# P times V one round later, ahead of the scores, in an attention stage that shares TensorE with its own turnings

**Profile.** One profiled execution on the slowest core, in us unless ns is written; L12 is line 12 of the kernel. 1 busy time (PEld: TensorE's weight loads), 2 busy tenths in 40 slices (PEclk: granted clock), 3 DMA queues, 4 the chain that ended last, 5 costly groups with the idle time before them and its releaser, 6 DMA issues.

```text
span 1068.9 us, 23724 instructions
## 1 busy us (share of the span) xinstructions
PE 1053.7 (99%) x8896; PEld 907.6 (85%) x8896; DVE 572.5 (54%) x1236; ACT 518.1 (48%) x961; POOL 382.2 (36%) x471
## 2 busy tenths in 40 slices
PE   6999999999999999999999999999999999999998
PEld 4777777777799888888888888898988888888887
DVE  6888888889734335335435455634533533533311
ACT  5788887878744334424333444532422423332322
POOL 2444444444532543533443444221212122222222
PEclk9999999999999999999999999999999999999999
DMA  6767685758586965866767787864565373565361
GB/s 168 212 194 208 187 232 180 216 184 239 202 291 251 344 243 214 313 241 244 290 236 260 268 326 258 293 224 160 196 228 207 140 283 143 203 208 196 99 216 61
DMA packets 82022, 236.72 MB, mean 221 GB/s; under 512 B 7440, under 2 KB 11536, under 8 KB 79888
## 3 DMA queue, kind: packets, MB, share of 16 engines
q1 hardware_dynamic: 81472, 234.97, 64.2%
q10 hardware_dynamic: 464, 0.59, 0.2%
HBM read 187.83 MB, written 47.71 MB: 220 GB/s over the span
## 4 chain that ended last, share of the span: by engine, by line
PE 95%; issue 1%; DVE 1%; ACT 1%; DMA 1%; ACTq 0%; POOL 0%; POOLq 0%; DVEq 0%
PE h_ps L699 30%; PE y_ps L749 19%; PE y_ps L753 19%; PE turned L667 8%; PE scores L648 6%; PE turned L628 6%; PE h_ps L726 4%; PE scores L642 1%; DVE probs L1024 1%; PE turned L621 1%; PE turned L632 1%; DMA x_raw<-kT_dram 1%; DVE probs L1033 0%; ACT probsT L866 0%; ACT expo L849 0%
## 5 line engine op out<-in xcount | busy, mean ns | idle before, releaser
L597 POOL TENSOR_TENSOR g_lo<-g,g_hi 128x512 fp32r<-128x512 f32 (+1 forms) x160 | 187.0, 1191 | 509.8 <-ACT g_hi L953 509.8
L699 PEld LDWEIGHTS h_ps<-x_ops,slot 128*128 128x128 f32 x2688 | 339.0, 191 | 11.5
L699 PE MATMUL h_ps<-x_ops,slot 128*128 128x256 f32 x2688 | 342.0, 282 | 0.0
L849 ACT ACTIVATE expo<-probs,neg_max 128x576 f32<-128x576 f32 x144 | 109.3, 776 | 40.6 <-DVE probs L1024 39.3
L1024 DVE TENSOR_SCALAR_CACHE_REDUCE probs<-scores,consts 128x576 f32<-128x576 f32 x144 | 112.4, 814 | 16.1 <-PE scores L648 14.5
L749 PE MATMUL y_ps<-g_hi,wout_hi 128*128 128x512 f32 (+1 forms) x320 | 119.4, 373 | 0.8 <-POOL g_lo L597 0.8
L749 PE MATMUL y_ps<-g_hi,wout_lo 128*128 128x512 f32 (+1 forms) x320 | 119.2, 373 | 0.0
L749 PE MATMUL y_ps<-g_lo,wout_hi 128*128 128x512 f32 (+1 forms) x320 | 118.9, 372 | 0.0
L667 PEld LDWEIGHTS turned<-v_nat,probsT 128*64 128x64 f32 x2624 | 85.0, 137 | 34.5 <-issue 22.0
L753 PE MATMUL y_ps<-wout_hi,g_hi 128*128 128x512 f32 x288 | 114.2, 397 | 0.0
L1033 DVE SCALAR_TENSOR_TENSOR probs<-probs,thresh,expo 128x576 f32<-128x576 f32 x144 | 112.5, 817 | 3.1 <-ACT expo L849 1.3
(11 more groups left out here) (90 smaller groups left out, 1389.8 us busy)
## 6 DMA issues: line engine op xcount, KB each, us to landing
slot<-ws SPq DMA_DIRECT2D x80, 1024.0 KB, 5.3
slot<-ws SPq DMA_DIRECT2D x64, 768.0 KB, 7.0
ws<-slot SPq DMA_DIRECT2D x16, 1024.0 KB, 5.2
ws<-prep SPq DMA_DIRECT2D x16, 1024.0 KB, 9.2
v_nat<-v_dram SPq DMA_DIRECT2D x16, 520.0 KB, 5.3
w_block<-w_in_dram SPq DMA_DIRECT2D x32, 256.0 KB, 5.5
wout_raw<-w_out_dram SPq DMA_DIRECT2D x32, 256.0 KB, 4.9
t_sum<-kT_dram SPq DMA_DIRECT2D x32, 144.0 KB, 4.4
```

Source lines behind the costliest of these rows:

```text
L597: pool.tensor_tensor(g_lo[:, q % 2, fi, 0:width], g[:, fi, 0:width], g_hi[:, q % 2, fi, 0:width].bitcast(F32), ALU.subtract).then_inc(g_lo ...
L699: last = pe.matmul(h_ps[:, bank, 0:HALF_T], slot[:, q % 3, wp, a, kb * P:(kb + 1) * P], x_ops[:, b, xp, kb * HALF_T:(kb + 1) * HALF_T], st ...
L849: act.activation(expo[:, side], probs_at(w, 0, SEQ), ACT.Exp, bias=neg_max[:, side:side + 1], scale=-1.0).then_inc(exp_done, 1)
```

**Starting point.**

| | before |
|---|---|
| time, median of 3 runs | 1071.37 us (1071.13 to 1071.38) |
| the profiled execution: time, span | 1070.78 us, 1068.9 us |
| granted TensorE clock, whole span | 1.00 |
| PE, DVE, ACT, POOL busy, whole span | 1053.7, 572.5, 518.1, 382.2 us |
| PE, DVE, ACT, POOL busy from 60 to 240 us (attention) | 178.91, 158.14, 145.50, 81.38 us of 180.00 |
| PE busy from 280 us to the end (feed-forward) | 783.31 us of 789.00 |
| idle of ACT ahead of the exponentials, 60 to 240 us | 21.1 us, 20.4 of it behind DVE L1024 |
| weight loads of L667 that came behind ACT's copy, 60 to 240 us | 1.9 us in 5 waits |

**Reference program.**

```python
# q, k, v: 4 batches x 8 heads x 576 x 64, f32; tau = 0.02
scores = scale * np.matmul(q, k.transpose(0, 1, 3, 2))
thresh = np.max(scores, axis=-1, keepdims=True) - tau
scores = np.where(scores >= thresh, scores, -1000000000.0)
scores = scores - np.max(scores, axis=-1, keepdims=True)
attn = np.exp(scores)
attn = attn / (np.sum(attn, axis=-1, keepdims=True) + 1e-09)
out = np.matmul(attn, v)
# then, on 2304 tokens x 512, two feed-forward layers with 2048 hidden:
h = x @ w_in;  x = (h * np.clip(h + 3.0, 0.0, 6.0) / 6.0) @ w_out
h = x @ w2_in; x = (h - np.tanh(h)) @ w2_out
```

**Change tried.** In every round but the first of a head pair, TensorE multiplies by V the units that were turned one round earlier, and does so behind the turnings of this round and in front of its scores. Round 0 multiplies the last two full units of the pair before, round 1 its tail unit. As `turned_a` and `turned_b` are no longer known to be copied when a round begins, the first turning of a round waits until both units of the round before lie in `probsT`. VectorE takes the output one round later, and what is left of the last pair is multiplied behind the last round. The work of every engine is otherwise what it was.

```diff
+        def multiplied_in(r, first):
+
+            if r == 0:
+                return () if first else (-3, -2)
+            return turned_in(r - 1, first)
...
             def pair(i, par, first, last):
                 for r in range(ROUNDS):
-                    units = turned_in(r, first)
-                    for n, u in enumerate(units):
+                    for n, u in enumerate(turned_in(r, first)):
                         pe.wait_ge(masked, UNITS * i + u + 1)
+                        if n == 0 and not (first and u == 0):
+                            pe.wait_ge(probsT_ready, UNITS * i + u)
                         if r == 1 and n == 0 and not (isinstance(i, int) and i < 2):
                             pe.wait_ge(x_written, i - 1)
                         if n == 1 and TAIL_UNIT in scored_in(r, last):
                             pe.wait_ge(s_taken, UNITS * i + TAIL_UNIT - 1)
                         turn_probs(within(par, u)[0])
                     if r == 0 and not (isinstance(i, int) and i < 2):
                         pe.wait_ge(o_normed, i - 1)
                         turn_o(par)
+                    for u in multiplied_in(r, first):
+                        multiply(i, par, u)
                     for u in scored_in(r, last):
...
-                    for u in units:
-                        w, side = within(par, u)
-                        v_par = par if u >= 0 else 1 - par
-                        pe.wait_ge(probsT_ready, UNITS * i + u + 1)
-                        if u == 0:
-                            pe.wait_ge(v_loaded[par], 8 * (i - par) + 16)
-                        if w % 2 == 0:
-                            out_left(i if u >= 0 else i - 1, w)
-                        times_v(w, side, v_par)
+
+            def multiply(i, par, u):
+                w, side = within(par, u)
+                v_par = par if u >= 0 else 1 - par
+                pe.wait_ge(probsT_ready, UNITS * i + u + 1)
+                if u == 0:
+                    pe.wait_ge(v_loaded[par], 8 * (i - par) + 16)
+                if w % 2 == 0:
+                    out_left(i if u >= 0 else i - 1, w)
+                times_v(w, side, v_par)
 
             pairs(pe, pair)
+            for u in (-3, -2):
+                multiply(PAIRS, 0, u)
...
             def finish(i, par, r, first):
 
-                if r == 0:
-                    if not first:
-                        take_o(i - 1, 1 - par, TAIL_UNIT)
-                else:
-                    take_o(i, par, 2 * r - 1)
+                if r > 1:
+                    take_o(i, par, 2 * r - 3)
+                elif not first:
+                    take_o(i - 1, 1 - par, TAIL_UNIT if r else TAIL_UNIT - 1)
 
             pairs(dve, pair)
+            take_o(PAIRS - 1, 1, TAIL_UNIT - 1)
             take_o(PAIRS - 1, 1, TAIL_UNIT)
```

**Estimate beforehand.** TensorE was taken to bound the kernel; new waits of 1.25 us a pair, less the old waits, leave 1.1 us, over 15 pairs some 16 us. Forecast 1086 us, 1074 to 1096 us in 8 of 10 cases.

**After the run.** Slower: a run takes 2.4% more time than it did.

| | before | after |
|---|---|---|
| time, median of 4 runs each | 1071.38 us (1071.13 to 1071.58) | 1096.36 us (1095.90 to 1097.41) |
| ratio, 95% interval | | 1.0236 (1.0222 to 1.0250) |
| the profiled execution: time, span | 1070.78, 1068.9 us | 1095.90, 1094.1 us |
| PE busy from 60 to 240 us | 178.91 us | 167.69 us |
| DVE, ACT busy from 60 to 240 us | 158.14, 145.50 us | 146.47, 137.53 us |

A forecast was written before the change was run, and what follows sets the result against it.

The forecast's parts named there:

- What bounds the stage: Attention stage: TensorE bounds the kernel, 178.91 of 180.00 us busy, with turnings, scores and P times V following without a gap.
- a wait of P times V on the copy of its own round: TensorE's wait for ScalarE's copy, removed by the change; little of it exposed, 0.1 to 0.2 us a pair.
- No change outside the attention stage: Feed-forward stage: claimed to stay as it is.
- The loop of scores, take, exponential, rounding, copy and next turning: Across TensorE, VectorE and ScalarE: 5.0 us until the next turning; round behind the scores at least 3.8 us, 3.4 without rounding.
- the wait of the next turnings for ScalarE's copy: TensorE at the start of rounds: added waits of 0.4 us in round 1, 0.15 in round 2, 0.5 in round 4.
- a small wait of round 3 for a score take: TensorE in round 3: second turning waits for a take that now comes late, about 0.2 us.
- The prediction's way to the other side: Takes and copies start a few tenths earlier, TensorE runs gapless, only old waits go: 1069 us; a faster kernel got 0.12.

**Why the prediction had the direction and the loop, but too little of the loss.**

- **What bounds the stage: right.** The prediction had TensorE bound, with 178.91 of 180.00 us busy between 60 and 240 us, and little to be won from a wait of P times V on the copy of its own round. The unchanged kernel shows 1.9 us of such waits in that stretch, so the change had almost nothing to remove. The Trainium skill ("Perfetto Trace Analysis", section "Optimization Strategy") says where to look: find the gaps on the engine that you optimise, and what they wait for. In this trace TensorE had nearly no such gaps before the change, 1.1 us in 180.
- **No change outside the attention stage: right.** From the last turning of a normalised output to the end both kernels take 768.0 us.
- **The loop of scores, take, exponential, rounding, copy and next turning: right in kind, and near in size partly by luck.** The prediction put the scores 1.3 us later in TensorE's round, let the round behind them be no shorter than 3.8 us, and came to 1.25 us of waits and 1.1 us of loss a pair. With VectorE's output take moved ahead of its score takes, so that no wait for the output was left, the kernel took 1086.58 us, and a pair 18.56 us instead of 17.58. All of TensorE's idle time was then at the turnings behind ScalarE's copy: 11.1 us in 180, or about 1.15 us a pair. Single rounds missed by up to 0.3 us either way and offset each other. One path through the loop, from the scores at 162.45 to the turnings at 168.21, took 5.8 us where the prediction had 5.0: from the score take on it was as forecast (4.11 us for 4.07), but the take itself came 1.65 us behind the scores instead of 0.92, since VectorE was still masking and taking an output. And 1.1 us over 15 pairs, added to 1071.4 us, gives about 1088 us and not the 1086 us that was forecast, so the nearness of 1086 to 1086.58 is luck.
- **The step that failed: the prediction took the wait of the next turnings for ScalarE's copy, with a small wait of round 3 for a score take, for all that the new order adds.** Its sum had no term for the output buffer. `out_ps`, which P times V writes, is a single PSUM buffer, and P times V of the next round may only write it when VectorE has taken it. In VectorE's order that take stands *behind* the two score takes of its round. Before the change this was harmless, since P times V came behind the scores anyway and the next one was a whole round away: the trace of that kernel shows no wait of TensorE for this take. Now P times V comes first, so its output waits for scores that TensorE makes after it, and the next P times V is only the turnings (1.13 us) away from those scores. From the trace of the changed kernel: scores at 134.10, score takes at 134.91 and 135.65, output take from 136.39 to 136.68, P times V at 136.73. That is 2.63 us, where scores and turnings fill 2.30 us (1.17 and 1.13). Between 60 and 240 us TensorE's matmuls waited 9.6 us for that take and 1.9 us at the turnings for the copy. Moving the output take alone ahead of the score takes gave back 9.8 of the 25.0 us: 1096.4 to 1086.6 us. This is the share that the prediction of 1086 us missed, and with it the result, 1096.36 us, came to lie just above its range of 1074 to 1096 us.
- **The two causes are in series and don't simply add.** With only the gate on the turnings relaxed to what each PSUM buffer needs, the kernel took 1096.7 us, as if nothing had been done: the wait for the output stayed (9.6 us of TensorE's matmuls before this edit, 10.0 us with it). With the output take moved first, the same relaxing gave 3.9 us (1082.7 us).
- **The rest belongs to the same late scores.** Easing the take, the gate, ScalarE's order (weight roundings ahead of the exponentials instead of behind them) and a wait of round 3 for a score take brought the kernel to 1075.4 us, 21 of the 25 us, though P times V still ran one round late and in front of the scores. So the main cause of the 25 us is waits of TensorE that the new order creates, the one for the output first of all: TensorE was busy 178.91 of 180 us before and 167.69 us after, and its work did not get longer (by an estimate from busy time and pair length, 17.5 us a pair before and 17.4 us with all four eased). What these waits have in common, by the traces, is that the scores became the last work of TensorE's round, so that what VectorE and ScalarE queue behind the scores reaches TensorE's next instructions too late. VectorE's waits for full score units between 60 and 240 us fit this, 9.2 us before and 21.3 us after, but they don't measure the loss: with the output take moved they were 7.9 us while 15 us of loss remained. That the place of the scores is the common root was not shown by a run of its own, since the run that put P times V behind the scores met another wait (below). Of TensorE's idle time left at 1075.4 us nearly all, 4.0 of 4.4 us in 180, is one wait a pair in round 0, where the tail unit is turned into the buffer that the unit just before it used and must wait for ScalarE's copy. Whether it is the whole of the last 4 us was not tried.
- **The prediction's way to the other side, 1069 us with nothing waiting, did not come.** It needed takes and copies a few tenths earlier than its sum had them. In the changed kernel the score take came 0.81 us behind the scores, where the sum had 0.92 us, and with the output take moved ahead it came up to 1.65 us behind.
- **Delaying by a round needs buffers too.** With P times V one round late but behind the scores the kernel took 1144.8 us: the two `probsT` buffers were then full when ScalarE wanted to copy the next units (62.3 us of its waits in 180 us), and the turnings waited for the copy. The Trainium skill ("Perfetto Trace Analysis", section "Optimization Strategy") says that the same gap repeating on the engine that should be saturated can mean too few buffers. The traces agree so far that the waits come in every pair alike and stand at `out_ps` and `probsT`; but moving one line in VectorE's order, with no buffer added, won back 9.8 us. The section "Matmuls" of the same page advises to rotate independent matmul groups through different PSUM banks, so that one is emptied while the next is made. No run here shows that: neither a second `out_ps` nor a third `probsT` was tried.

**What to carry to other kernels.**

When a step on the bounding engine is moved, list every buffer that it reads or writes, and for each follow the *other* engine's queue from the moment the buffer is full or free: what stands in front of the releasing instruction there? A consumer that was in the right order for the old place can be behind the wrong work at the new one, and one line moved in its queue (the output take) was worth 9.8 us here. And where several waits stand in series, try them together as well as alone: relaxing the gate on the turnings gave nothing alone and 3.9 us behind the output take's move, and the whole set gave 21 us.

**What the runs showed that was not expected.**

- A saturated engine hides loops that are nearly closed. Before the change TensorE waited almost nowhere, yet by its rows the way from a score through VectorE and ScalarE to the end of the copies was 4.9 us; a shift of 1.3 us in a round of 3.7 us was enough to expose it on every pair.
- An eased wait can lengthen another round: with the roundings moved, round 2 went from 4.07 to 3.58 us and round 3 from 3.75 to 4.09 us, as a score take that had ended 0.04 us behind the start of round 3's first turning now ended 0.62 us behind it, and the second turning waits for it.
